# A fused attention and two-MLP kernel: the second MLP product by seven sums in 19 of 24 blocks instead of 9, with a third buffer for loaded weights

## What was changed

`by_sums` is true from block 2 of stage 0 on and from block 0 of stages 1 to 3, except in the last blocks of stages 0, 1 and 2: 3 + 5 + 5 + 6 = 19 blocks. Their second products' weights are summed by POOL and split by ACT and DVE also where the first product's weights are split on the spot. A third raw buffer `w_raw2` takes part from product 42 on, in turn with the other two, so a run is loaded once the run three before it is split. Leads: first products from stage 0 block 2 on are split 5 (ACT) and 4 (DVE) products ahead instead of 4 and 3; S products 6 and 5, where the first product isn't fetched. The forms P7, P2 and P4 are partly one or two products later, in all S blocks: P2 at the second product's number 6 instead of 5, P4 at 10 instead of 8 (its difference at 8 instead of 6). Stores of split weights stand three products earlier in SP's order, mixing items every 24 products, with one set of offsets. The bank plan flips by which bank is free.

```diff
-    FIRST_KEPT, FLIP = 1, 0
+    FIRST_KEPT, SUMS_FROM, THIRD_FROM = 1, (2, 0, 0, 0), 42
...
     def by_sums(s, j):
-        return s % 2 == 1 and FIRST_KEPT <= j and (s == STAGES - 1 or j < NJ - 1)
+        return SUMS_FROM[s] <= j and (s == STAGES - 1 or j < NJ - 1)
...
-        high_at.setdefault(q - (7 if kind == "S" else 4), []).append(q)
-        low_at.setdefault(q - (6 if kind == "S" else 3), []).append(q)
+        low_lead[q] = 4 if kind == "G" and q >= number["G", 0, 2, P1] else 3 if kind != "S" else 6 if kept(number["G", s, 2 * n, P1]) else 5
+        high_at.setdefault(q - low_lead[q] - 1, []).append(q)
+        low_at.setdefault(q - low_lead[q], []).append(q)
...
-            sums_at.setdefault(number["G", s, n, P1] + {P5: -5, P7: -5, P6: -4, P3: 0}[k], []).append(q)
+            sums_at.setdefault(number["G", s, n, P1] + {P5: -5, P7: -5, P6: -4, P3: 0}[k] + 3 - low_lead[q], []).append(q)
...
-            sums_at.setdefault(q - {P5: 11, P7: 16, P6: 9, P3: 9}[k[0]], []).append(q)
+            first = {P5: 11, P7: 16, P6: 9, P3: 9} if low_lead[q] == 6 else {P5: 9, P7: 14, P6: 9, P3: 8}
+            sums_at.setdefault(q - first[k[0]], []).append(q)
...
+        third = run[0] >= number["G", 0, 2 * SUMS_FROM[0], P1]
+        x = min(range(2 + third), key=lambda x: loaded[x][-1:] or [-1])
...
+            at = runs[raw_before[r]][-1]
+            at = at - low_lead[at] + 1
...
-                                (P7, m0 + 2, m0 + 4), (P2, None, m0 + 5), (P4, m0 + 6, m0 + 8)):
+                                (P7, m0 + 2, m0 + 4), (P2, None, m0 + 6), (P4, m0 + 8, m0 + 10)):
...
-    MIX_FROM, MIX_STEP, ITEMS = 4, {1: 23, 2: 22}, 2 * HC
+    MIX_FROM, MIX_STEP, ITEMS = 4, 24, 2 * HC
...
+        w_raw = (w_raw0, w_raw1, sb("w_raw2", [P, 4, KC * P]))
...
-                        if stored(n):
-                            store_split(n)
+                        if n + 3 < Q and stored(n + 3):
+                            store_split(n + 3)
```

More of the change, by code:

```diff
@@ L103, in planned @@
         at = dict(zip(ks, at))[k[0] if kind == "S" else k]
-        at = at if j % 2 == FLIP else (at + 3) % 6
+        if j == SUMS_FROM[s] and kind == "G" and n % 2 == 0 and k == P1:
+            flip[s] = j % 2 if free.index(0) < free.index(3) else 1 - j % 2
+        at = at if j % 2 == flip[s] else (at + 3) % 6
         return [at + d for d in range(HC)] if kind == "S" else [at]
     banks, before = {}, {}
-    free, last_use = list(range(6)), {}
+    free, last_use, flip = list(range(6)), {}, {}
     for q, (kind, s, n, k) in enumerate(prods):
@@ L325, in mixer_kernel @@
         sb("rest_of_make0", [P, 2 * P])
-        w_raw = (w_raw0, w_raw1)
         with ExitStack() as a:
@@ L392, in mixer_kernel @@
         g_in, small_in, acc_in, xa_in = (sem(n) for n in ("g_in", "small_in", "acc_in", "xa_in"))
-        w_in = [sem(f"w_in{i}") for i in range(2)]
+        w_in = [sem(f"w_in{i}") for i in range(3)]
         kept_out, kept_in = ([sem(f"{n}{i}") for i in range(RING)] for n in ("kept_out", "kept_in"))
@@ L607, in load_weights @@
                 def load_weights(r):
-                    if r >= 2:
-                        split(sp, runs[r - 2][-1])
+                    if raw_before[r] is not None:
+                        split(sp, runs[raw_before[r]][-1])
+                    elif r >= 2:
+                        for i in range(2):
+                            sp.wait_ge(xn_out[i], 8 * NP_)
                     kind, s, n, k = prods[runs[r][0]]
@@ L839, in weight_sum @@
                     weights_in(pool, r)
-                    a11, a12, a21, a22 = (w_raw[r % 2][:, n] for n in range(4))
+                    a11, a12, a21, a22 = (w_raw[raw_at[r]][:, n] for n in range(4))
                     p5, p6 = product_of(r, P5), product_of(r, P6)
@@ L1200, in hidden_relu @@
                             all_made(act, s + 1)
+                        if s == 0:
+                            for i in range(2):
+                                act.wait_ge(xn_out[i], 8 * NP_)
                     if g % 2 == 1 and h == C11:
@@ L1429, in gather @@
                         wait(dve, ev_done, added_before[q] or 0)
+                        if s and j == 0 and k[0] == P1:
+                            dve.wait_ge(acc_in, 32 * s)
                         for b, ds in added[q]:
```

61 lines of the change are left out of this document (34 added, 27 removed).

## The program it belongs to

```python
q_n, k_n = (rmsnorm(q, g_q), rmsnorm(k, g_k))
attn = softmax(scale * q_n @ k_n.T)            # per head
x = (attn @ v) as (4, 448, 768)
# first MLP, after a layer norm of x
ch = np.maximum(xn @ w_ch1, 0.0) @ w_ch2
x = x + ch
# second: u = x + (x^T @ U @ V)^T, rank 32
ch = np.maximum(u @ w_ch1, 0.0) @ w_ch2
return u + ch
```

## Baseline

| what | us |
|---|---|
| median of 3 runs | 1674.16 (1673.86, 1674.16, 1680.89) |
| the profiled execution | 1675.43 |
| its span in the profile | 1673.6 |
| PE busy | 1632.0, 98% |
| DVE busy | 1140.2, 68% |
| ACT busy | 736.8, 44% |
| POOL busy | 482.8, 29% |

### Profiler output for the unedited kernel

The page is one execution under the profiler, slowest core; times in us unless marked ns, Lnnn a source line. Parts: engine busy times, 40 slices in busy tenths (PEclk is TensorE's granted clock), DMA queues, the critical chain, the costliest instruction groups (busy, mean ns, idle before and its releaser), DMA issues.

```text
span 1673.6 us, 27323 instructions
## 1 busy us (share of the span) xinstructions
PE 1632.0 (98%) x9878; PEld 1452.8 (87%) x9878; DVE 1140.2 (68%) x1934; ACT 736.8 (44%) x1637; POOL 482.8 (29%) x426
## 2 busy tenths in 40 slices
PE   9999988899999999999999999999999999999998
PEld 7766666688999999998899999999999899999998
DVE  6877788865556558838766787556645783766667
ACT  5777887852333224413433343323323431443333
POOL 5666777811111114201220132111111330122211
PEclk9999999999999999999999999999999999999999
DMA  4223333223555356452355355445535754234541
GB/s 124 73 66 89 88 121 117 84 86 116 183 179 188 126 193 215 167 192 93 129 181 185 121 190 186 164 143 175 186 122 179 254 188 150 81 123 161 170 169 68
DMA packets 92308, 243.68 MB, mean 146 GB/s; under 512 B 10160, under 2 KB 41008, under 8 KB 92176
## 3 DMA queue, kind: packets, MB, share of 16 engines
q1 hardware_dynamic: 92176, 241.94, 43.3%
HBM read 162.07 MB, written 79.82 MB: 145 GB/s over the span
## 4 chain that ended last, share of the span: by engine, by line
PE 78%; DVE 2%; ACT 1%; DMA 1%; issue 1%; SPq 0%; DVEq 0%; ACTq 0%
PE mm_ps L1002 35%; PE mm_ps L1021 26%; PE mm_ps L1011 12%; PE mm_ps L956 1%; PE sc_ps L1033 1%; PE sc_ps L1043 1%; PE sc_ps L943 1%; PE mm_ps L935 1%; PE sc_ps L977 1%; DMA w_kept<-w_hl 0%; DVE acc L1432 0%; PE sc_ps L1051 0%; ACT e_t L1120 0%; DVE h_lo L1396 0%; DVE w_hl L1360 0%
## 5 line engine op out<-in xcount | busy, mean ns | idle before, releaser
L1002 PE MATMUL mm_ps<-in_hi,w_hl 128*128 128x448 f32 x2016 | 589.5, 368 | 1.2 <-DVE ht L1417 1.1
L1021 PE MATMUL mm_ps<-h_hi,w_hl 128*128 128x448 f32 x1440 | 417.2, 367 | 0.0
L1002 PEld LDWEIGHTS mm_ps<-in_hi,w_hl 128*128 128x128 f32 x2016 | 379.0, 188 | 32.3 <-issue 2.0
L1002 PE MATMUL mm_ps<-in_lo,w_hl 128*128 128x448 f32 x1008 | 368.9, 366 | 0.0
L1021 PEld LDWEIGHTS mm_ps<-h_hi,w_hl 128*128 128x128 f32 x1440 | 270.7, 188 | 22.4
L1021 PE MATMUL mm_ps<-h_lo,w_hl 128*128 128x448 f32 x720 | 263.7, 366 | 0.0
L1157 ACT ACTIVATE w_hl<-w_raw 128x384 fp32r<-128x384 f32 (+1 forms) x382 | 173.1, 469 | 157.1 <-PE mm_ps L1021 78.0
L1441 DVE TENSOR_TENSOR acc<-mm_ps,acc 128x448 f32<-128x448 f32 x180 | 103.8, 618 | 201.0 <-PE mm_ps L1021 200.9
L1011 PE MATMUL mm_ps<-h_hi,w_hl 128*128 128x448 f32 x756 | 220.9, 367 | 0.5 <-issue 0.5
L1002 PEld LDWEIGHTS mm_ps<-in_lo,w_hl 128*128 128x128 f32 x1008 | 189.7, 188 | 14.7
L1360 DVE TENSOR_TENSOR w_hl<-w_raw,w_hl 128x384 fp32r<-128x384 f32 (+1 forms) x382 | 194.3, 517 | 5.0 <-ACT w_hl L1157 4.5
(11 more groups left out here) (119 smaller groups left out, 2289.1 us busy)
## 6 DMA issues: line engine op xcount, KB each, us to landing
w_raw<-in_w SPq DMA_DIRECT2D x76, 768.0 KB, 5.4
w_kept<-w_hl SPq DMA_DIRECT2D x140, 384.0 KB, 6.3
w_hl<-w_kept SPq DMA_DIRECT2D x140, 384.0 KB, 3.9
qk<-in_qkv SPq DMA_DIRECT2D x23, 448.0 KB, 4.1
acc<-xres SPq DMA_DIRECT2D x6, 1344.0 KB, 9.8
qt_raw<-in_q_t SPq DMA_DIRECT2D x24, 224.0 KB, 2.9
v<-in_qkv SPq DMA_DIRECT2D x24, 224.0 KB, 2.6
xnrm<-st_n SPq DMA_DIRECT2D x24, 224.0 KB, 2.0
```

The source lines that it names most:

```text
L1002: last = nc.tensor.matmul(bank(q), w[a][:, c * P:(c + 1) * P], x[:, k, c], start=k not in ONTO and c == 0 and p == 0, stop=c == HC - 1 and ...
L1021: last = nc.tensor.matmul(bank(q, b), w[a][:, c * P:(c + 1) * P], x[:, half, 2 * c + b], start=half == 0 and c == 0 and p == 0, stop=half ...
```

## On the chip

Change in run time: -1.4%.

| | us |
|---|---|
| before, median of the runs on this chip | 1674.01 |
| after, median of 4 runs (1651.38 to 1655.50) | 1652.92 |
| ratio, 95% interval | 0.9863 (0.9842 to 0.9885) |
| forecast | 1642, range 1634 to 1657 |

The change made the kernel faster, by 21 us. (The ratio is estimated from all the runs; the quotient of the two medians is 0.9874, inside the interval.) The forecast was 32. So the sign and the range held, and the point was 11 us too low: what was removed came out as said, and what is late costs about twice what I gave it.

The account below looks back on a forecast made before the run. TensorE was taken to bound the kernel: 1675.4 us profiled, less 36.4 for matmuls, less 2 for mixing, plus 6 for lateness, gives 1643.0; with the median 1.3 below the profiled run, 1642 us, range 1634 to 1657.

Parts of the forecast that it names:

- The matmul term: Second products of ten converted blocks: 126 matmuls instead of 144 save 3.64 us each, 36.4 us less, all on the path.
- DVE's load: DVE's work in a new block, meetings with POOL included: 46 of 51 us in stage 0, 50 of 54 in stage 2.
- The third buffer: Raw weight loads: 9.1 us available against at most 8.8 needed, cost 0, or tenths of a us if late.
- The mixing step's 2 us: Mixing items every 24 products: PE's waits for xa's load in stage 1 shrink, 2 us less (bounds 0 and 2.4).
- Rival D: Whole blocks: each of 16 sums keeps DVE out 1 us, DVE becomes the bound, 1696 us; chance 0.05, in part 0.04.
- 0.7 us a block in eight, 0.2 in two: Lateness from DVE density in new blocks, stages 0 and 2 against block 0 of stages 1 and 3: 6 us more.
- the deadline of the P5 addition: Product 12 waits for P5's bank: 0.5 us spare, added low halves cost 0, up to 1 us a block otherwise.
- the second working: DVE over a new block: every second of 16 sums meets a two-SBUF-operand operation, 8 x 0.5 = 4 us more.
- the price of a meeting: A DVE operation beside a POOL sum: about 0.5 us lost on one of the two.
- The second deadline: Form P4's low half before product 26 of the block: 0.3 us spare where there were 3.
- rival B: Meetings delay every new block about 2 us, 1 at each of two deadlines: 1656 us, half as bad 1649; chance 0.23.
- Rival C: PE's slower pace, as in block 0 of stage 3, holding for eight blocks more: 1.08 us each, 1651; chance 0.10.

Follow-up runs that it names:

- experiment 1: The change, but POOL's sums for the second product in the ten new blocks touch 16 columns instead of 384: 1638.64 us.
- experiment 6: The change with form P5 split at product 11, and DVE adding the second product's P5, P6, P3 before the low half at the same number: 1646.44 us.
- experiment 7: Two kernels against experiment 6: first, form P4's low half ahead of the weights' low halves, 1646.04 us; second, form P4 one product earlier, 1650.79 us.
- Experiment 9: Repeats on one chip, nothing new edited: experiment 6's kernel, 1647.36 us, and the change itself, 1652.26 us.
- Experiment 8: The change with its three stage-0 blocks' second products by outputs again: 1656.70 us, one run.

## Looking back

### Why the prediction came out as it did

**Right.** The bound was TensorE. The matmul term was 36.4 us: 180 fewer, and a converted block that waits for nothing takes 51.07 us, as forecast (block 0 of stage 3 in experiment 1). DVE's load, 46 us in a stage-0 block, was 45.5. The third buffer brought no wait, and the lead of four products for the low halves held. The mixing step's 2 us were about right by chance: PE's 1.4 us for xa's load are gone, and 1.1 us of waits for the mixing's own operands (L1475, L1471) are new in stage 2. Rival D's price, 1 us for every one of 16 sums, did not come: what came was 0.8 in three meetings of a block that decide something. Its last sentence is wrong by its own sum: at half the price DVE would need 50 us in stage 0 and 54 in stage 2 and lose nothing, at two thirds some 17 us in all, which leaves about 20 us of gain, and not "near no change".

**Wrong in size: the term "0.7 us a block in eight, 0.2 in two", 6 us.** PE's idle time in the ten new blocks is 12.5 us (547.62 of length, 535.16 busy), where it was nothing. Here the working failed in two steps.

First, the deadline of the P5 addition, "I cost them at 0". I had let the added low half fit into an idle time of 0.80 us that DVE had ahead of the form in stage 3, waiting for ACT. That idle time was there and was used. But I had the meetings only in the second working, as an average: 8 x 0.5 us spread over a block. The row above shows them bunched: POOL begins the second product's sums when DVE frees their buffer, at 530.88, in the middle of the run of low halves that leads to the addition. So three meetings in a row fall ahead of it. 0.5 us of slack stood against 2.4 us of delay, and 1.3 to 1.5 us a block came out in stage 0, 0.6 to 2.0 in three blocks of stage 2, and 1.4 in block 0 of stage 3. I had given the last one 0.2, since no sums of a next block fall into it; its own second product's sums are what it meets. Block 0 of stage 1, given 0.2 as well, and two blocks of stage 2 lost nothing at this addition.

Second, the price of a meeting. 0.5 us was read from one row of before, where DVE came second. In the block above it is 0.8 for each of the three groups. Two DVE instructions in a group can each meet one of POOL's, and the other way round: POOL's 2.47 us for two sums that take 1.99 alone.

The Trainium skill's page "SBUF — State Buffer", section "Who interferes with whom", has the rule that the prediction used: the shared port pair is an exclusive lock, a VectorE instruction with two SBUF inputs contends there with a GpSimd instruction that reads SBUF, and one with at most one SBUF input does not. The trace agrees, 0.8 us being most of a sum's 1.01, and the additions with one input in PSUM keeping their 0.62. The rule taken literally at the first deadline would have sized this term better than my average did; taken over the whole block, as in rival D, it was far off, since most meetings fall where nobody waits.

**The second deadline** was placed rightly and priced wrongly in the other direction: 1.0 us in all in the kernel after. Experiments 6 and 7 show that it was real and hidden by the first. The sentence in rival B, that a stall gives DVE time to recover, so the two hardly add, was the right one. Rival B's 1656 needs both; half of it, 1649, is what one deadline gives. The measured 1652.92 lies between them, with one deadline missed and 4 us of pace and clock that B did not have.

**The sum again.** Forecast for the profiled execution: 1643.0. Measured: 1651.38. In the window of the table the forecast had +6 - 2 = 4 us beside the matmuls, measured are 13.6, so 9.6 too few. Term by term: 12.5 for the 6, -2.8 for the -2 (the idle time that left the other blocks, 1.4 of it the wait for xa), and 4.0 of busy time for which the sum had no term. The part ahead of it began 1.2 us earlier than in the execution of before (343.91 against 345.15), which the change does not touch: other executions of the same code begin it at 345.0 to 347.0.

**Rival C, the pace,** is part of the remainder. Of the 13.6 us, 4.0 are busy time, and 1.6 of these are the drop of the clock, which the prediction had left out of its sum. Experiment 9's execution of the same kernel has 3.1 us less of it (1285.08 against 1288.15), 1.6 of them for want of that drop, at nearly the same idle time. Rival C's size was right (1.08 us a block; 1.01 in the last section) and its form, a property of certain blocks, was not.

### What to carry to other kernels

When two engines share something, follow the meetings to each deadline one by one: ask which of the other engine's instructions start in the few microseconds ahead of it, not what share of all of them meets. If several deadlines in one loop are near, the first that is missed hides the others; mending it is worth less than its wait (9.4 us of waits gone, 7.1 of idle time, and in these runs 3 of the median), until the next ones are mended too. An earlier place in an in-order queue isn't always safer: what stands behind the moved instruction may be what the other engine waits for.

### What the runs showed of the hardware

**Two paces of matmuls at full clock.** Stage 3 block 2 in two kernels with the same matmuls, both with PE never idle and a granted clock of 1.00 (experiment 6's kernel in experiment 9, then experiment 7's first):

```profile
1434.75:1485.82 51.07, 51.07 (x253) 47.34 (x252) 35.25 (x42) 18.57 (x31) 8.22 (x8) 1.00 0.42 140
```

```profile
1433.23:1485.31 52.08, 52.08 (x253) 47.30 (x252) 35.27 (x42) 18.56 (x31) 8.23 (x8) 1.00 0.42 138
```

51.07 / 252 = 0.2027 us a matmul against 52.08 / 252 = 0.2067. A slow stretch often began at a wait of PE, as in the trace of before at product 12 of stage 2 block 5, from where it held for some 60 products. It also began without one, as in stage 3 block 0 of the second kernel above, and held for over 140. It came in different places in two executions of one kernel. What sets it stays open. At 5 us in one stage it is as large as the differences between the versions here. It may be why their runs spread over 4 to 9 us; with one profile a kernel or two that isn't shown. The idle times in the table depend on it far less: it moved the slack at the first deadline by 0.4 us above.

**A drop of the clock after a wait.** In the execution of after, stage 2 block 4, three windows in a row (the clock is the third number from the end):

```profile
1248.00:1250.50 2.50, 1.37 (x7) 1.30 (x8) 2.42 (x4) 1.48 (x4) 1.51 (x3) 1.00 0.83 320
1250.50:1254.00 3.50, 3.50 (x11) 3.14 (x10) 1.09 (x2) 1.34 (x3) 1.75 (x2) 0.51 0.00 0
1254.00:1257.00 3.00, 3.00 (x17) 2.70 (x17) 2.34 (x4) 1.71 (x3) 0.00 (x0) 1.00 0.00 0
```

PE had waited 2.0 us for the addition, ran on at full clock for 1.4 us, and was then granted about half, the lower of its two levels (1.2 and 2.4 GHz): 11 matmuls in 3.5 us where the next 3 us hold 17. The block took 57.81 us, and 56.19 in the repeated execution, which had the same wait of 2.0 us and no drop:

```profile
1224.47:1280.66 56.19, 54.19 (x277) 49.82 (x275) 49.81 (x65) 27.00 (x56) 19.09 (x18) 1.00 0.47 169
```

Experiment 8's kernel has the drop in the same block (57.79 us, clock 0.97), the change with forms P2, P4 back has not (clock 1.00), both with that wait. So such a wait can cost another 1.6 us, and need not. In the kernel with the sums held, with nine waits of up to 2.7 us, the window's clock was 0.99.

**Both sides of a meeting pay.** Beside sums a pair of low halves took 1.84 for 1.02 us and a form's low half 1.91 for 1.08; two sums took 2.47 for 1.99 beside low halves. That the one begun later is the one that pays fits the rows (the form begun at 532.39, under the sums of 530.88 to 533.35) and isn't tested. The additions that read PSUM took 0.61 to 0.62 us in both.
